# Causal attention with 576 queries: the 64-query tile moved from last to first, and the last key block's high and low parts put into one product

**Profile.** How to read it: one execution, slowest core, us unless ns; L and a number is a source line. 1 busy time by engine, 2 the same in 40 slices (tenths; PEclk the granted TensorE clock), 3 DMA queues, 4 the chain that set the end, 5 groups by cost and what they waited for, 6 DMA issues and landing times.

```text
span 934.4 us, 16735 instructions
## 1 busy us (share of the span) xinstructions
PE 903.9 (97%) x5992; PEld 889.8 (95%) x5992; DVE 613.6 (66%) x1306; ACT 471.8 (50%) x1044; POOL 363.7 (39%) x463
## 2 busy tenths in 40 slices
PE   4699999999999999999999999999999999999998
PEld 4588899999999999999999999999999999999998
DVE  6699787866756567553336677686666775776750
ACT  3587677776655656553223454443444442444420
POOL 6589766664453545421011242322133322223200
PEclk9899999999999999999999999999999999999999
DMA  8344232231121221100031343222222121121101
GB/s 266 123 145 139 76 115 68 68 102 61 53 72 48 81 67 42 57 2 29 1 125 50 96 142 101 69 62 78 76 92 68 46 68 60 54 68 46 47 1 68
DMA packets 29251, 70.86 MB, mean 76 GB/s; under 512 B 3361, under 2 KB 14673, under 8 KB 29073
## 3 DMA queue, kind: packets, MB, share of 16 engines
q1 hardware_dynamic: 29164, 69.78, 23.7%
q10 hardware_dynamic: 4, 0.00, 0.0%
HBM read 59.88 MB, written 9.88 MB: 75 GB/s over the span
## 4 chain that ended last, share of the span: by engine, by line
PE 93%; DVE 3%; issue 2%; ACT 1%; DMA 1%; POOL 0%; ACTq 0%; DVEq 0%
PE bank L1653 27%; PE bank L1492 24%; PE bank L1660 16%; PE bank L1512 8%; PE bank L1445 6%; PE bank L1473 6%; PE bank L1459 5%; DMA f_qk<-x_raw 1%; PE bank L1545 0%; DVE w_lo_even L1148 0%; PE bank L1566 0%; ACT soft L784 0%; DVE soft L1102 0%; DVE w_lo L1080 0%; PE bank L1555 0%
## 5 line engine op out<-in xcount | busy, mean ns | idle before, releaser
L1492 PE MATMUL bank<-xs_hi,w_hi 128*128 128x256 f32 (+1 forms) x576 | 174.4, 303 | 0.9 <-ACT h_raw L768 0.7
L1492 PE MATMUL bank<-xs_hi,w_lo 128*128 128x256 f32 (+1 forms) x576 | 170.3, 296 | 0.0
L1492 PE MATMUL bank<-xs_lo,w_hi 128*128 128x256 f32 (+1 forms) x576 | 170.2, 296 | 0.0
L643 POOL TENSOR_SCALAR soft<-soft,rden 128x384 f32<-128x384 f32 (+4 forms) x144 | 90.6, 649 | 119.6 <-DVE rden L1088 103.4
L1492 PEld LDWEIGHTS bank<-xs_hi,w_hi 128*128 128x128 f32 x576 | 108.9, 189 | 2.0 <-issue 1.2
L1492 PEld LDWEIGHTS bank<-xs_lo,w_hi 128*128 128x128 f32 x576 | 109.1, 189 | 0.8
L1492 PEld LDWEIGHTS bank<-xs_hi,w_lo 128*128 128x128 f32 x576 | 109.0, 189 | 0.0
L1102 DVE CUSTOM_DVE_ANT_0 soft<-bank,causal 128x384 f32<-128x384 f32 (+4 forms) x144 | 79.2, 559 | 39.4 <-PE bank L1445 38.6
L729 ACT ACTIVATE soft<-soft,neg_max 128x384 f32<-128x384 f32 (+4 forms) x144 | 88.6, 616 | 24.1 <-DVE neg_max L1102 23.0
L1111 DVE TENSOR_TENSOR pt_lo<-bank,pt_hi 128x384 fp32r<-128x384 f32 (+4 forms) x144 | 70.8, 501 | 45.3 <-ACT pt_hi L736 44.1
L1660 PE MATMUL bank<-g_hi,wd_lo 128*128 128x384 f32 x288 | 96.2, 334 | 0.0
(11 more groups left out here) (147 smaller groups left out, 2273.2 us busy)
## 6 DMA issues: line engine op xcount, KB each, us to landing
qk_raw<-in_qk SPq DMA_DIRECT2D x32, 576.0 KB, 3.9
raw_even<-in_w SPq DMA_DIRECT2D x18, 512.0 KB, 3.8
raw_odd<-in_w SPq DMA_DIRECT2D x17, 512.0 KB, 3.5
w_raw<-in_w SPq DMA_DIRECT2D x16, 384.0 KB, 4.0
v_raw<-in_v SPq DMA_DIRECT2D x32, 160.0 KB, 2.2
y_raw<-y_dram SPq DMA_DIRECT2D x3, 1536.0 KB, 7.5
outT<-o_stage SPq DMA_DIRECT2D x24, 192.0 KB, 1.9
raw_even<-in_w SPq DMA_DIRECT2D x6, 256.0 KB, 3.6
```

The lines of the kernel that those rows point to most:

```text
L643: nc.gpsimd.tensor_scalar(part, part, rden[n % 2][:, i:i + 1], 1.0, ALU.mult, ALU.mult).then_inc(prob_done, 1)
L1492: ins = nc.tensor.matmul(up_ps[g][:, 0:width1(c)], up1_w(w, f, g, kc), x[:, kc, 0:width1(c)], start=(kc == 0 and at == 0), stop=(kc == KC ...
```

**Old kernel.**

- median of 3 runs: 936.56 us (935.4 to 936.79)
- the profiled execution: 936.22 us, of which the profile's span is 934.4 us
- TensorE (PE) busy: 903.9 us (97%), 5992 matmuls
- VectorE (DVE) busy: 613.6 us (66%)
- ScalarE (ACT) busy: 471.8 us (50%)
- GpSimd (POOL) busy: 363.7 us (39%)
- mean granted clock of TensorE: 0.996
- PE idle in wait of the first load (DMA `f_qk`): 10.3 us, once
- PE idle in wait of the front's probabilities (POOL `soft`): 6.9 us, 4 times
- PE idle in wait of `neg_max` from DVE, ahead of the score matmuls: 3.7 us, 3 times
- chain that ended last: PE 93%, DVE 3%, issue 2%

**Reference program.**

```python
# q, k, v: (4, 8, 576, 64), s: (4, 8, 576), float32
scores = scale * np.matmul(q, k.transpose(0, 1, 3, 2))
cum = np.cumsum(np.maximum(s, 0.0), axis=-1)
bias = -(cum[:, :, :, None] - cum[:, :, None, :])
scores = np.where(causal, -1e9, scores + np.minimum(bias, 0.0))
attn = softmax(scores)                      # with 1e-9 added to the sum
x = np.matmul(attn, v)                      # -> (2304, 512)
x = np.maximum(np.maximum(x @ w1, x @ w2), x @ w3) @ w_out       # d_ff 768
out = ((x @ w_a) * (x @ w_b)) @ w2_out                           # d_ff 1536
```

**Change tried.** The tiles of a head become 64, 128, 128, 128, 128 queries, which see 64, 192, 320, 448 and 576 keys. For the first 8 heads tile 2 has the 64 queries 256 to 319. The last tile's transposes take four key blocks of 128. Its last 64 keys (512 to 575) are transposed by one more transpose, the corner, of which ScalarE puts the high part in partitions 0 to 63 of a 64-column block and VectorE the low part in partitions 64 to 127; the last block of v holds rows 512 to 575 twice, so one 64-column product takes the place of the two of the high and the low part. Columns that the transposes read and no one writes are cleared at the start by GpSimd.

```diff
-ROWS = [min(P, SEQ - P * i) for i in range(QT)]
-KEYS = [min(P * (i + 1), SEQ) for i in range(QT)]
...
+LAST = SEQ - P * (QT - 1)
+KEYS = [LAST + P * i for i in range(QT)]
...
+def rows(n, i):
+
+    return LAST if i == 0 or n < PARTIAL and i == 2 else P
...
+        def blocks(i):
+            return min(i + 1, QT - 1)
...
+        def corner_pt(part):
+            return pt_hi[DH * part:DH * part + DH, CORNER:CORNER + LAST]
+
+        def corner_tr(m):
+            return tr_bank(m, corner(m))[0:DH, P - LAST:P]
...
+            def corner_hi_copy(m):
+                act.wait_ge(tr_done, TT[m + 1])
+                nc.scalar.activation(corner_pt(0), corner_tr(m), ACT.Copy).then_inc(pt_hi_done, 1)
...
                 exp(n, 4)
+                corner_hi_copy(m)
...
+            def corner_lo_sub(m):
+                dve.wait_ge(pt_hi_done, TT[m + 1])
+                nc.vector.tensor_tensor(corner_pt(1), corner_tr(m), corner_pt(0).bitcast(F32), ALU.subtract
                                         ).then_inc(pt_lo_done, 1)
...
                     reciprocal(n)
                 if rows:
                     max_2(c, rows[0])
+                corner_lo_sub(m)
...
                     if i < tile_count(m):
                         pt_lo_sub(m, i)
+                    if i == QT - 1 and live(m):
+                        corner_lo_sub(m)
...
-                for j in reversed(range(i + 1)):
-                    at = OFF[i] + P * j
-                    ins = nc.tensor.transpose(tr[:, j * ROWS[i]:j * ROWS[i] + P], soft[m % 2][:, at:at + P], ident[:, :])
+                for j in range(blocks(i)):
+                    at, to = OFF[i] + P * j, j * rows(m, i)
+                    ins = nc.tensor.transpose(tr[:, to:to + P], soft[m % 2][:, at:at + P], ident[:, :])
...
+            def corner_transpose(m):
+                pe.wait_ge(pt_lo_done, TT[m] + corner(m) - 2)
+                nc.tensor.transpose(tr_bank(m, corner(m))[:, 0:P], soft[m % 2][:, TRI - P:TRI], ident[:, :]
+                                    ).then_inc(tr_done, 1)
...
-                pe.wait_ge(pt_lo_done, TB[m + 1])
+                pe.wait_ge(pt_lo_done, TT[m + 1] - 1)
...
+                    if lo > 0 and first == 0:
+
+                        pe.wait_ge(pt_lo_done, TT[m + 1])
+                    todo = [(j, pt) for j in range(QT - 1) if P * j < hi for pt in (pt_hi, pt_lo)]
...
+                pe.wait_ge(pt_lo_done, TT[m + 1])
+                nc.tensor.matmul(pv_ps[:, SEQ - LAST:SEQ], v_st[m % 2][:, QT - 1, :], pt_hi[:, CORNER:CORNER + LAST],
+                                 start=False, stop=True).then_inc(pv_done, 1)
...
+                if tile_count(m) < QT:
+                    corner_transpose(m)
                 share(n, 2)
+                if tile_count(m) == QT:
+                    corner_transpose(m)
...
+                    if step == QT - 1 and live(m):
+                        corner_transpose(m)
...
+    v_tiles[:, SEQ:] = v_tiles[:, SEQ - LAST:SEQ]
```

More of the change, by code:

```diff
@@ L23 @@
 QT = -(-SEQ // P)
-ROWS = [min(P, SEQ - P * i) for i in range(QT)]
-TOP = [P - r for r in ROWS]
-QUERY = [P * i - t for i, t in enumerate(TOP)]
-KEYS = [min(P * (i + 1), SEQ) for i in range(QT)]
-OFF = [sum(KEYS[:i]) for i in range(QT)]
+LAST = SEQ - P * (QT - 1)
+KEYS = [LAST + P * i for i in range(QT)]
+OFF = [P * i * (i + 1) // 2 for i in range(QT)]
 TRI = OFF[-1] + QT * P
+F_KEYS = [P, 2 * P]
 BANK = 512
@@ L33 @@
 PT_STEP = SEQ - P
-PT_COLS = PT_STEP * (QT - 1) + SEQ
-ZERO = P * (QT - 1)
+PT_COLS = PT_STEP * (QT - 2) + SEQ
+ZERO = KEYS[-1] - P
+CORNER = SEQ + PT_STEP
 FRONT = HEADS
@@ L57, with query, corner @@
 TB = [sum(len(tiles(x)) for x in range(n)) for n in range(N_JOBS + 1)]
+TT = [sum(len(tiles(x)) + 1 for x in range(n)) for n in range(N_JOBS + 1)]
+def rows(n, i):
+    return LAST if i == 0 or n < PARTIAL and i == 2 else P
+def query(n, i):
+    return KEYS[i] - rows(n, i)
+def corner(n):
+    return len(tiles(n))
 def queries(n):
@@ L324, in program @@
         init_done, st_init = sem("init_done"), sem("st_init")
-        tail_zero = sem("tail_zero")
+        tail_zero, pads_zero = sem("tail_zero"), sem("pads_zero")
         qk_loaded = [sem(f"qk_loaded{r}") for r in range(QK_RING)]
@@ L375, in scored @@
         def scored(n, i):
-            return soft[n % 2][TOP[i]:P, OFF[i]:OFF[i] + KEYS[i]]
+            return soft[n % 2][0:rows(n, i), OFF[i]:OFF[i] + KEYS[i]]
         def f_cols(i):
-            return slice(P * i, P * i + KEYS[i])
+            return slice(P * i, P * i + F_KEYS[i])
         def f_score(j, i):
@@ L423, in t_sb, with pt_view @@
             return t_first if c == 0 else t_later
-        def pt_view(pt, i):
-            at, skip = (P * i, 0) if i < QT - 1 else (P, P * (i - 1))
-            return pt[:, at:at + PT_STEP * (i + 1)].rearrange("p (j n) -> p j n", j=i + 1)[:, :, skip:skip + ROWS[i]]
+        def blocks(i):
+            return min(i + 1, QT - 1)
+        def pt_view(pt, n, i):
+            at = min(query(n, i), PT_COLS - PT_STEP * blocks(i))
+            skip = query(n, i) - at
+            return pt[:, at:at + PT_STEP * blocks(i)].rearrange("p (j n) -> p j n", j=blocks(i))[:, :, skip:skip + rows(n, i)]
         def tr_view(m, k):
             i = tiles(m)[k]
-            return tr_bank(m, k)[:, TOP[i]:TOP[i] + (i + 1) * ROWS[i]].rearrange("p (j n) -> p j n", j=i + 1)
+            return tr_bank(m, k)[:, 0:blocks(i) * rows(m, i)].rearrange("p (j n) -> p j n", j=blocks(i))
+        def corner_pt(part):
+            return pt_hi[DH * part:DH * part + DH, CORNER:CORNER + LAST]
+        def corner_tr(m):
+            return tr_bank(m, corner(m))[0:DH, P - LAST:P]
         def early_w2(n):
@@ L641, in normalise, with clear_pads @@
                 i = tiles(n)[k]
-                part = soft[n % 2][:, OFF[i]:OFF[i] + KEYS[i]]
-                nc.gpsimd.tensor_scalar(part, part, rden[n % 2][:, i:i + 1], 1.0, ALU.mult, ALU.mult
-                                        ).then_inc(prob_done, 1)
+                nc.gpsimd.tensor_scalar(scored(n, i), scored(n, i), rden[n % 2][0:rows(n, i), i:i + 1], 1.0,
+                                        ALU.mult, ALU.mult).then_inc(prob_done, 1)
+            def clear_pads(b, which, done):
+                for i in which:
+                    nc.gpsimd.memset(soft[b][:, OFF[i] + KEYS[i]:OFF[i] + P * (i + 1)], 0.0).then_inc(done, 1)
             def split_v(n):
@@ L671, in _ @@
                 if j < 2:
-                    nc.gpsimd.memset(soft[j][:, OFF[-1]:TRI], 0.0).then_inc(tail_zero, 1)
+                    clear_pads(j, (3, 4), tail_zero)
                 if j == 3:
@@ L682, in _ @@
                     upper(n + 1)
+                if n < 2:
+                    pool.wait_ge(f_tr_done, FRONT - 1 + n)
+                    clear_pads(n, (0, 1, 2), pads_zero)
                 if live(n):
@@ L728, in exp @@
                 i = tiles(n)[k]
-                nc.scalar.activation(scored(n, i), scored(n, i), ACT.Exp, bias=neg_max[n % 2][TOP[i]:P, i:i + 1],
-                                     scale=-1.0, accum_out=sums[n % 2][TOP[i]:P, i:i + 1]).then_inc(exp_done, 1)
+                nc.scalar.activation(scored(n, i), scored(n, i), ACT.Exp, bias=neg_max[n % 2][0:rows(n, i), i:i + 1],
+                                     scale=-1.0, accum_out=sums[n % 2][0:rows(n, i), i:i + 1]).then_inc(exp_done, 1)
             def pt_hi_copy(m, k):
-                act.wait_ge(tr_done, TB[m] + k + 1)
+                act.wait_ge(tr_done, TT[m] + k + 1)
                 if k == 0:
                     need(act, pv_done, m)
-                nc.scalar.activation(pt_view(pt_hi, tiles(m)[k]), tr_view(m, k), ACT.Copy).then_inc(pt_hi_done, 1)
+                nc.scalar.activation(pt_view(pt_hi, m, tiles(m)[k]), tr_view(m, k), ACT.Copy).then_inc(pt_hi_done, 1)
+            def corner_hi_copy(m):
+                act.wait_ge(tr_done, TT[m + 1])
+                nc.scalar.activation(corner_pt(0), corner_tr(m), ACT.Copy).then_inc(pt_hi_done, 1)
             def other_half(x):
@@ L1095, in neg_scores @@
                 dve.wait_ge(score_done, TB[n] + k + 1)
-                need(dve, tr_done, TB[max(n - 1, 0)])
+                need(dve, tr_done, TT[max(n - 1, 0)])
                 if n < 2:
                     dve.wait_ge(f_tr_done, FRONT - 1 + n)
[L1099 to L1106, removed]
+                at, r = score_at(n, i), rows(n, i)
+                nc.vector.tensor_tensor_reduce(scored(n, i), score_ps[0:r, at:at + KEYS[i]],
+                                               causal[0:r, ZERO + r - KEYS[i]:ZERO + r], -SCALE, 3.0e38, ALU.add, ALU.min,
+                                               neg_max[n % 2][0:r, i:i + 1]).then_inc(neg_done, 1)
             def pt_lo_sub(m, k):
-                dve.wait_ge(pt_hi_done, TB[m] + k + 1)
+                dve.wait_ge(pt_hi_done, TT[m] + k + 1)
                 i = tiles(m)[k]
```

(31 more changed lines are left out.)

**Effect.** The edit cost 1.1% of the run time.

The changed kernel took 946.81 us (median of 4 runs, 942.15 to 949.18) against 936.23 us for the kernel before (935.40 to 936.79, 4 runs): a ratio of 1.0113, 95% interval 1.0095 to 1.0132. (The ratios here are estimated from the single runs, without those more than 1.5% above the fastest of the same kernel, and can differ from the quotient of two medians.) The times of the changed kernel spread over 7 us, those of before over 1.4 us; which VectorE instructions lose their turn differs between its two profiles. The profiled execution took 942.15 us, the quickest of the four, so that it shows only part of the loss.

A forecast was written before the change was run, and what follows sets the result against it. The prediction took TensorE, busy for 97% of the span, to bound the kernel where the change acts: 936.6 - 5.6 saved + 3.3 lost = 934.3 us, said as 934.2, range 930.8 to 937.6.

The forecast's parts named there:

- The saved TensorE time: On TensorE, 1.6 us from products with v over 32 heads and 3.1 plus 0.9 us from score tiles: 5.6 us saved.
- my sum: Whole kernel: 936.6 us less 5.6 us saved plus 3.3 us lost gives 934.3 us.
- The wait for the corner in six sparse slots: TensorE waits about 0.5 us for VectorE's corner subtraction behind the max in each of six sparse slots: 3 us lost.
- The step that failed: New TensorE waits: only the corner's counted, 3 us in six sparse slots and 0.3 us in the others.
- The strongest way to the other side: Longer transpose-to-low-part chain costs 0.3 us in each of 16 dense slots, partial slots 1 us: about 940 us; slower: chance 0.13.

The follow-up runs named there:

- the second profile of the changed kernel: The changed kernel run once more, unaltered, against the kernel before: 951.29 us median of 4 runs, ratio 1.0148; the profiled run took 951.08 us.

**Why the prediction was wrong.**

The prediction was 934.2 us, in a range of 930.8 to 937.6, and the kernel took 946.81.

**The main cause.** The short tile became the first, and GpSimd's scaling of its probabilities became an instruction on 64 partitions, where every tile before was scaled on 128. The change has it in these lines, which the diff above leaves out:

```diff
-                part = soft[n % 2][:, OFF[i]:OFF[i] + KEYS[i]]
-                nc.gpsimd.tensor_scalar(part, part, rden[n % 2][:, i:i + 1], 1.0, ALU.mult, ALU.mult
-                                        ).then_inc(prob_done, 1)
+                nc.gpsimd.tensor_scalar(scored(n, i), scored(n, i), rden[n % 2][0:rows(n, i), i:i + 1], 1.0,
+                                        ALU.mult, ALU.mult).then_inc(prob_done, 1)
```

Behind such an instruction a VectorE subtraction of two SBUF operands can be shut out over several GpSimd instructions that follow one another: an `xs_lo` (the low part of the next chunk's input, made at the end of slots 8 and 16) of 0.49 us took 3.84 us, a `w_lo` (the low part of a piece of weights, made in slots 1 to 6) of 0.69 us took 2.36 us, and TensorE waits for what VectorE makes there. With the short tile scaled on 128 partitions and all the rest of the change kept, the kernel took 930.71 us (0.9957 of before, 0.9945 to 0.9968). So this one detail costs about 16 us, more than the slowdown of 10.6 us. That it is the turn of VectorE that costs the time is shown by a second run: with waits added on GpSimd, so that VectorE goes first, the changed kernel took 933.62 us.

**The saved TensorE time was about right.** I added up 5.6 us: one of two 64-column products for each head, and 64 score columns fewer in four tiles, 0.18 us for a whole head. From the end of `output` in slot 17 to that in slot 32 the changed kernel takes 218.7 us in place of 221.2, 0.16 us less in each of 15 slots. The last product with v did take 0.05 us. In all, with the short tile scaled on 128 partitions, the kernel is 4.3 us quicker than before (935.02 us in the runs beside it), where my sum gave 2.3. In that profile TensorE also stood idle 3.3 us less up to the `output` of slot 1 (17.8 us for 21.1), for the first load and the front's probabilities above all, which my sum does not have; how the difference divides is open.

**The wait for the corner in six sparse slots was right, a little high.** I said 0.5 us each. Those slots take 10.64 us in place of 10.52, where the matmuls alone should have shortened them by 0.18 us; so about 0.3 us each is lost.

**The step that failed** is the other half of the accounting: against the savings I set one new wait of TensorE, the corner's, at 3.3 us, and every other new wait at nothing, without a reason. The runs showed in its place 5.9 us of waits for `xs_lo` in the first profile with two stretches at half the clock, and in the second 5.5 us of these and 9.0 us of waits for `neg_max` in slots 1 to 6. I looked at GpSimd's share (39% busy) and at what VectorE had more to do, and not at what the two do to each other in time. The trace of before already held the warning at the end of slot 8, beside three `xs_lo`:

```profile
117.83 1.05 POOL L643 TENSOR_SCALAR soft<-soft,rden 128x128 f32<-128x128 f32 x1 [1.09 <-PE bank L1445]
```

The mean of this scaling is 0.42 us; there VectorE won the turn. The strongest way to the other side that I named, a longer chain in the dense slots, did not happen: those slots became shorter, by 0.08 us (13.74 for 13.82) and by 0.24 us (15.53 for 15.77).

**The stall is dearer than its wait.** In slot 8 TensorE stood for 3.01 us and then ran at the granted clock 0.50 (1.2 GHz) for about 5.5 us, so that 5.2 us were lost across slots 8 and 9. The Trainium skill, page "TensorE: Matmul & The Clock Gate", section "What's actually happening", tells of a clock that falls after idle time and comes back after sustained work; the trace agrees (0.50 from within the wait of 3.01 us on, 1.00 again from 125 us on). Behind the same wait in the second profile of the changed kernel the clock stayed at 0.50 for some 3.4 us only, so this part of the price varies between runs.

**A term that I did not have** is the second layer, where the change does nothing. It takes 377.0 us between two fixed matmuls in place of 375.3, and 375.5 us with the buffers at their old addresses: 1.7 us for a shift of 192 bytes.

What stays open: why the partition count of GpSimd's first instruction decides, and when. In the kernel before, with an instruction added on VectorE so that `xs_lo` arrived 0.01 us ahead of GpSimd's start, 0.14 us behind it and 0.64 us behind it, VectorE was never shut out (936.20, 935.73 and 936.18 us), and in the changed kernel it is at 0.17 us. Yet a `w_lo` that came 0.25 us behind the start of a scaling on 64 partitions was let in behind that one instruction. No run shows what passes between the two engines.

**What to carry to other kernels.**

Where VectorE subtracts two SBUF operands while GpSimd has several instructions in a row, look at single instructions of both in the stretches that TensorE waits for, and force the order with a wait if it matters: waits added on GpSimd made this kernel 13 us quicker (933.62 us for 946.81). Keep GpSimd's instructions on 128 partitions if the rows beyond are harmless; half the rows saved nothing here (0.31 us on 64 partitions, 0.32 on 128) and cost 16 us, which is shown for this kernel alone. When a tile order changes, list each instruction whose partition count changes with it, on every engine and not only on the one that bounds the kernel.

**What the runs showed of the hardware that I had not expected.**

- A GpSimd instruction on 64 partitions at the head of a row of instructions can let GpSimd keep VectorE out at the next boundaries, at the ends of five scalings of probabilities in slot 8; with 128 partitions and the same arrival (VectorE 0.17 us behind GpSimd's start), VectorE went in at once and GpSimd's next instruction took 0.99 us in place of 0.42. The Trainium skill, page "SBUF — State Buffer", has it in section "Who interferes with whom" that the order of issue decides who is blocked and not the shape of the operation, and in section "SBUF: two separate sides" that whoever starts first has the shared ports for its whole instruction while the other is blocked. Here the shape decided at equal order, and VectorE stood through six instructions; the measurement decides.
- VectorE can win although GpSimd's record starts first: by 0.14 us in the kernel before with a reciprocal of 48 columns added on VectorE (`xs_lo` 0.43 us, GpSimd's instruction 0.72), and in slot 1 of the changed kernel with the short tile scaled on 128 partitions, where GpSimd had started its row of scalings 0.99 us before `w_lo` came.
- The same matmuls of the second layer ran 0.3 to 0.5% slower in five profiles with buffers 192 bytes lower: starts of 384-column matmuls lay 0.177 us apart in places in place of 0.173.
- VectorE's reciprocal is dear by the column: 0.15 to 0.19 us for 5 columns, 0.41 for 48, 0.91 for 128.
